# Order of roundings and rests in the output stage, and the spread of token sums over the fold steps, in a fused attention and feed-forward kernel

## The edit

In the fold, two of the 28 token sums leave step 7; one goes to step 12 and one to step 14, and the sums between shift accordingly. In the output stage, ScalarE rounds plain tile 1 ahead of the weight sum T2, copies result 0 out and rounds tile 2 ahead of the weight sum T4, and rounds the first side part of the first pair behind tile 3. VectorE makes the rest of tile 1 ahead of the rest of T1 and of the last `combine`, the rest of tile 2 ahead of the sum T4, and the rest of tile 3 ahead of the rest of T4 and the side sums. No instruction is added or removed.

```diff
-        SUMS_STEP = (0, 0, 2, 3, 1, 2, 1, 3, 1, 3, 1, 3, 1, 3, 1, 3)
+        SUMS_STEP = (0, 0, 2, 3, 1, 2, 1, 1, 1, 3, 1, 3, 2, 3, 2, 3)
...
                     middle(f, 1, 2, 1, 3, 5, 0)
                     tile_hi(0)
                     middle(f, 1, 3, 2, 4, 0, 2)
+                    tile_hi(1)
                     weight_sum_hi(W_T2)
                 else:
                     middles(f, 1)
-            tile_hi(1)
             weight_sum_hi(W_T3)
-            weight_sum_hi(W_T4)
             result(0)
             tile_hi(2)
-            side_part_hi(PLAIN, 0)
+            weight_sum_hi(W_T4)
             result(1)
             tile_hi(3)
+            side_part_hi(PLAIN, 0)
             side_part_hi(PLAIN, 1)
             side_part_hi(PLAIN, 2)
             result(2)
...
                     tile_lo(0)
                     weight_sum(W_T2, W_T3, W_T2, ALU.add, 5)
+                    tile_lo(1)
                     weight_sum_lo(W_T1, 1)
                 combine(f, 1)
-            tile_lo(1)
+            tile_lo(2)
             weight_whole(W_T4, 1, 0, 6)
             weight_sum(W_T4, W_T4, W_T2, ALU.subtract, 7)
             weight_sum_lo(W_T2, 2)
-            tile_lo(2)
             weight_sum_lo(W_T3, 3)
+            tile_lo(3)
             weight_sum_lo(W_T4, 4)
             side_sums(PLAIN)
-            tile_lo(3)
             for g in range(4):
                 side_part_lo(PLAIN, g)
```

## What the kernel has to compute

```python
# clustered attention: 2 batches x 8 heads, 768 tokens, head size 64, 16 clusters -> x: (1536, 512)
x = moe(x)           # h = x @ w_in (512x2048); g = P(h) / Q(|h|); g @ w_out (2048x512)
def _moe2_ref(x, w1, w2, w3, w_out):   # x 1536x512, w1 and w2 512x1024, w3 1024x1024, w_out 1024x512
    a = x @ w1
    b = x @ w2
    h = a * b @ w3
    return (h @ w_out).astype(np.float32)
```

## The kernel as it stood

| | before |
|---|---|
| median time | 742.1 us |
| the profiled execution's own time | 743.05 us |
| its span in the trace | 741.3 us |
| TensorE matmul (PE) busy | 726.8 us, 98% |
| VectorE (DVE) busy | 537.2 us, 72% |
| ScalarE (ACT) busy | 432.6 us, 58% |
| GpSimd (POOL) busy | 356.7 us, 48% |
| mean granted TensorE clock | 0.991 |

### Its profile

The page is one execution under the profiler, slowest core; times in us unless marked ns, Lnnn a source line. Parts: engine busy times, 40 slices in busy tenths (PEclk is TensorE's granted clock), DMA queues, the critical chain, the costliest instruction groups (busy, mean ns, idle before and its releaser), DMA issues. The chain is left out here.

```text
span 741.3 us, 13271 instructions
## 1 busy us (share of the span) xinstructions
PE 726.8 (98%) x5057; PEld 604.9 (82%) x5057; DVE 537.2 (72%) x863; ACT 432.6 (58%) x770; POOL 356.7 (48%) x266
## 2 busy tenths in 40 slices
PE   7899999999999999999999999999999999999998
PEld 6667777777767788888888888878789999998898
DVE  6888888888855577678676786775875565578883
ACT  4366667767646888877766677773443323224442
POOL 5068788787885646742222223540204566562032
PEclk9699999999999999999999999999999999999999
DMA  7234545545421352000000032002100011000111
GB/s 165 61 94 128 143 125 150 147 112 148 111 55 35 116 160 73 1 0 1 1 0 1 1 113 79 37 28 86 57 29 29 30 30 31 28 0 15 44 57 57
DMA packets 67023, 47.79 MB, mean 64 GB/s; under 512 B 30544, under 2 KB 59408, under 8 KB 66960
## 3 DMA queue, kind: packets, MB, share of 16 engines
q1 hardware_dynamic: 66960, 46.95, 23.1%
HBM read 28.35 MB, written 3.15 MB: 42 GB/s over the span
## 5 line engine op out<-in xcount | busy, mean ns | idle before, releaser
L573 POOL TENSOR_TENSOR G<-TT,G 128x512 fp32r<-128x512 f32 x47 | 61.1, 1300 | 150.1 <-ACT G L452 150.1
L2143 POOL TENSOR_TENSOR PSUMS<-PSUMS,P 128x768 f32<-128x768 f32 x64 | 108.2, 1690 | 16.8 <-ACT P L1756 8.8
L1756 ACT ACTIVATE P<-psum 128x768 f32<-128x768 f32 x96 | 76.3, 810 | 47.0 <-PE psum L1449 46.7
L1978 DVE TENSOR_REDUCE psum<-psum 128x1 f32<-128x768 f32 x90 | 86.4, 959 | 20.1 <-PE psum L1449 19.1
L1449 PE MATMUL psum<-G,WSPLIT 128*128 128x512 f32 x360 | 86.8, 390 | 0.2 <-POOL G L573 0.2
L1449 PE MATMUL psum<-XT,WSPLIT 128*128 128x512 f32 x360 | 86.5, 389 | 0.0
L500 DVE SCALAR_TENSOR_TENSOR HH<-UU,ABSB,psum 128x512 f32<-128x512 f32 x48 | 35.9, 748 | 69.0 <-ACT TT L430 68.9
L1449 PEld LDWEIGHTS psum<-G,WSPLIT 128*128 128x128 f32 x360 | 67.3, 188 | 15.1 <-POOL G L573 0.9
L1449 PEld LDWEIGHTS psum<-XT,WSPLIT 128*128 128x128 f32 x360 | 67.6, 188 | 14.0
L1449 PE MATMUL psum<-P,V 128*32 128x194 f32 x1536 | 76.0, 332 | 0.1
L1449 PE MATMUL psum<-XT,SW 128*128 128x384 f32 x384 | 71.7, 334 | 0.0
(11 more groups left out here) (169 smaller groups left out, 1512.3 us busy)
## 6 DMA issues: line engine op xcount, KB each, us to landing
W3R<-in_moe_w SPq DMA_DIRECT2D x8, 512.0 KB, 3.6
RAWF<-in_moe_w SPq DMA_DIRECT2D x16, 256.0 KB, 3.2
RAWQK<-in_q SPq DMA_DIRECT2D x16, 192.0 KB, 3.2
RAWQK<-in_k SPq DMA_DIRECT2D x16, 192.0 KB, 3.8
BQS<-OPS SPq DMA_DIRECT2D x16, 192.0 KB, 2.8
OPS<-OPS SPq DMA_DIRECT2D x16, 192.0 KB, 3.0
V<-in_v SPq DMA_DIRECT2D x16, 192.0 KB, 2.7
XT<-XH SPq DMA_DIRECT2D x64, 48.0 KB, 2.1
```

The lines of the kernel that those rows point to most:

```text
L573: nc.gpsimd.tensor_tensor(G[:, n % 2, 1, :], TT[:, n % 4, :], G[:, n % 2, 0, :].bitcast(F32), ALU.subtract).then_inc(g_lo, 1)
L1756: nc.scalar.activation(P32[:, (2 * u + n) % 4, :, 0:QS].rearrange("p (x y) n -> p x y n", x=2), score_banks(u, n).rearrange("p x (y n) -> ...
L1978: nc.vector.tensor_reduce(rows[:, n:n + 1], maxima_banks(u, n), AX.XY, ALU.max).then_inc(sm_free, 1)
L2143: nc.gpsimd.tensor_tensor(total, P32[:, (2 * u) % 4, :, 0:QS] if n == 1 else total, P32[:, (2 * u + n) % 4, :, 0:QS], ALU.add).then_inc(p_ ...
```

## Expected

The prediction took TensorE to bound both stages, with only its gaps to be won: -1.1 + 0.4 - 1.2 = -1.9 us, so 742.1 - 1.9 = 740.2 us, with 739.3 to 741.3 us for 8 times in 10.

## Timing with the edit

About level: a run takes 0.29% less time than it did.

The changed kernel takes 739.96 us (median of 22 runs, 739.07 to 742.22), the kernel before 742.13 us in the same measurement (22 runs, 741.31 to 743.67). The ratio is 0.9971, 95% interval 0.9964 to 0.9978: 2.2 us faster, 1.6 to 2.7.

A forecast was written before the change was run, and what follows sets the result against it.

The forecast's parts named there:

- TensorE bounds both stages, so only its gaps can be won: Fold and output stage: TensorE runs without a gap except where VectorE hands it a rest too late.
- The three tile waits are worth 1.1 to 1.3 us: Output stage, plain tiles 1, 2 and 3: waits of 0.18, 0.52 and 0.42 us go, counted as -1.2 us.
- The gap in the fold closes, -1.1 us, because three token sums stood before the rest and two leave: Fold, before the step at 533.06 us: a 1.08 us gap closes as about 1.1 us of VectorE time leaves.
- A second sum in step 14, ahead of the last rest of the fold, costs 0.4 us: End of the fold: 0.5 us more VectorE work makes the last rest 0.3 us late, 0.4 with the hand-over.
- The weight sums and side parts that moved back still come in time: Output stage, behind the rests: only the pairs want them, from about 697 us, so nothing is given back.
- The sum: Whole kernel: -1.1 + 0.4 - 1.2 = -1.9 us, from 742.1 to 740.2 us, faster by 0.26%.

## Looking back

### Why the prediction was right, and which of its terms were not

The main cause of the 2.2 us: the new order in the output stage removes three waits of TensorE for the rests (the low parts of its operands, which VectorE makes from ScalarE's rounded ones) of plain tiles 1, 2 and 3. The four tiles shrink from 23.76 to 21.80 us, and with that order alone the kernel took 740.06 us against 742.36 us. The new spread of the token sums adds only 0.4 us, because it closes one gap of TensorE and opens another.

- *TensorE bounds both stages, so only its gaps can be won.* Right. Outside the two stages nothing moved (116.50 us of products between them, 43.1 us of pairs behind them), and the fold and the tiles changed by what their gaps did.
- *The three tile waits are worth 1.1 to 1.3 us.* The mechanism was right, the size wrong: they were worth 1.96 us. The prediction took the idle time in the rows (0.18 + 0.52 + 0.42 us) and set the measured starts against a tile's busy time of 5.64 us. But tiles without a wait start 5.44 us apart while their rows say 5.60 us, since the modelled end of a group's record lies 0.16 us behind the point where the next group can start. A wait therefore costs its idle time and these 0.16 us; and the group started behind a wait took another 0.1 us more to its successor's start (5.56 us for tile 3 before, 5.44 after), for a reason that no run shows. Three waits: 1.12 + 3 x 0.16 + 3 x 0.1 = 1.9 us. The term should have been starts against starts: 23.76 - 4 x 5.44 = 2.0 us.
- *The gap in the fold closes, -1.1 us, because three token sums stood before the rest and two leave.* It closed but for 0.06 us, and was worth 1.26 us (a start 4.52 us after the last became 3.26, where other steps take 3.20). The two sums had cost 1.07 us by their starts (531.16 to 532.23 us before), and 0.19 us of waiting for the sum ahead of them went with them. But the count of sums was only one of two reasons for the gap. The sum that stayed took 1.64 us instead of 0.55 while GpSimd ran a subtraction of 1.60 us beside it, and in the changed kernel it still does; with GpSimd's work moved two steps later and all three sums left in place, that sum took 0.55 us and the start came after 3.44 us, 1.08 us sooner than before. The whole kernel then took 741.29 us against 742.36 us. The Trainium skill, page "SBUF — State Buffer", section "Who interferes with whom", says: "A DVE instruction with two SBUF inputs contends with a GpSimd instruction that reads SBUF". The trace agrees: both have two inputs in SBUF, and the stretch followed GpSimd's operation to where it was moved (1.44 us there).
- *A second sum in step 14, ahead of the last rest of the fold, costs 0.4 us.* The direction was right, the size was half: 0.90 us. The time between the starts of the last fold step and its forerunner, and on to the products, grew from 5.60 to 6.50 us. The prediction counted 0.5 us for one more operation. But each of the two sums that then stand there has to wait for the operation directly before it, so two starts came 0.65 and 0.67 us behind their forerunners instead of 0.47; the last rest came 0.85 us later against the step before it (554.95 - 552.26 = 2.69 us became 555.43 - 551.89 = 3.54 us). With a pair of sums that needn't wait for their neighbours, the wait was 0.19 us instead of 0.58 and the second sum cost 0.46 us, about what had been predicted.
- *The weight sums and side parts that moved back still come in time.* Right: the first pair starts 5.44 us behind tile 3, without a wait, and the pairs run on to the end.
- *The sum.* Predicted -1.1 + 0.4 - 1.2 = -1.9 us; by the stages -1.26 + 0.90 - 1.96 = -2.3 us; measured -2.2 us. The total came closer than its terms partly by luck: the gains were put 0.8 us too small for the tiles and 0.2 us too small for the gap in the fold, the loss in step 14 was put 0.5 us too small, and so the errors partly cancel.

What was not foreseen at all is that the tile waits are not separate gains. When tile 1 alone was made sooner, tile 2 could start no sooner than before, since what it waits for had not moved: its wait grew from 0.52 to 1.00 us, tile 3's stayed (0.43 us), and the kernel stayed where it was (ratio 0.9999, 0.9986 to 1.0012). And although the rows name VectorE as the releaser, ScalarE's new order alone brought 1.46 of the 1.96 us: ScalarE had been rounding tile 2 behind a weight sum that it stood idle for, 4.53 us in the kernel before.

### What to carry to other kernels

Take the cost of a TensorE gap from start to start against an undisturbed group, not from the idle time in its row; here the rows showed 57% of it. Where an engine is blamed for a late operand, look one step further back at what the other engine in the chain was waiting for in program order, and move the whole chain: one link alone only shifts the wait to the next tile. When small work is spread over slots, put it where nothing waits behind it (here the last step and one with room: 738.61 us against 742.11 us), and choose the pieces by their dependences and by what GpSimd does beside them, not by their number.

### What the runs showed of the hardware

- A VectorE operation on 128x384 float32 that needn't wait for its forerunner starts 0.46 or 0.47 us behind it, though its record lasts 0.55 us; one that waits through a semaphore for the operation directly ahead starts 0.58 to 0.67 us behind it. The hand-over on the same engine thus costs 0.1 to 0.2 us each time.
- A VectorE operation on 128x384 with two SBUF inputs beside a GpSimd one grew from 0.55 to 1.64, 1.38 or 1.44 us. Each time it ended 0.41 or 0.42 us after GpSimd's operation had ended (529.92 + 1.60 = 531.52 us and 530.30 + 1.64 = 531.94 us in the changed kernel; 532.30 + 1.29 = 533.59 us and 532.56 + 1.44 = 534.00 us with GpSimd's work moved). So it looks held until GpSimd is done, and not slowed by a factor. Operations on 128x1024 in the output stage agree: 1.22 us became 2.05 us, and the end came 1.09 us after GpSimd's (674.04 + 1.88 = 675.92 us and 674.96 + 2.05 = 677.01 us before). VectorE's rest with one input in PSUM wasn't stretched: 0.69 us at 527.50 us, beside a GpSimd operation from 526.65 to 529.07 us.
- The record of a group of 24 matmuls of 512 columns outlasts the next possible start by 0.16 us. The Trainium skill, page "TensorE: Matmul & The Clock Gate", section "Step-by-step: what each phase is for", describes that the run-out of one matmul overlaps the start of the next. Starts 5.44 us apart under records of 5.60 us are in line with it, but the ends of matmul records are modelled, so the size of the overlap isn't shown here.
